# A fused channel attention and two expert layers: first block's inputs prepared earlier, GpSimd and VectorE in turns

### What does this kernel compute?

```python
# q, k, v: (6016, 256) f32; w_in: (256, 2048), w_out: (2048, 256), twice
qn = q / (norm(q, axis=0) + 1e-6);  kn = k / (norm(k, axis=0) + 1e-6)
s = kn.T @ qn / tau                       # 256 x 256
a = softmax(s, axis=-1)                   # row sum + 1e-9
x = v @ a
h = x @ w_in1;   x = (h * clip(h + 3, 0, 6) / 6) @ w_out1
h = x @ w_in2;   x = (relu(h) ** 2) @ w_out2
```

### Which lines change?

The first block's x gets its own plan. `load_v(0)` signals its two token halves separately. `w_in1` quarter 0 is loaded ahead of v, quarters 2 and 3 behind the last norm sum, and they have buffers of their own. VectorE turns the first half of v before the norms and the second behind them, and makes all four combinations of x; ScalarE makes the seven high parts in the order `X0_HI`, spread from the norms to the folds; the low parts are dealt to GpSimd (`X0_LO_POOL`) and VectorE (`X0_LO_DVE`), with semaphores that let the two take turns. GpSimd makes `w_in1_lo` in between, and its later list is ordered anew. The last pair of tiles is scored row half by row half, and VectorE waits for the first half alone ahead of scaling it. The fold waits for `att_T_lo` only ahead of the matmuls that read it, and the first group waits for two, four and six of its weights in place of all six. In the diff, declarations of semaphores and the renumbered waits of the later blocks (their count of `x_lo_ready` no longer holds the first block's seven) are cut.

```diff
+X0_HI = (0, 3, 5, 1, 2, 4, 6)
+X0_LO_POOL = (0, 3, 5)
+X0_LO_DVE = (1, 2, 4, 6)
...
         w_out1_raw = at(116, "w_out1_raw", [P, NF, C], F32)
-        w_in1_raw = [at(kb, f"w_in1_raw{g}", [P, KC, BANK], F32) for g, kb in enumerate((124, 128, 108, 112))]
+        w_in1_raw = [at(kb, f"w_in1_raw{g}", [P, KC, BANK], F32) for g, kb in enumerate((124, 128, 132, 136))]
...
+                    landed = v0_loaded[t] if p == 0 else v_loaded
                     for a in range(QUAD):
-                        sp.dma_start(v_raw[a * SQ:(a + 1) * SQ, t, 0:width(p) // SQ, :], src[a]).then_inc(v_loaded, 16)
+                        sp.dma_start(v_raw[a * SQ:(a + 1) * SQ, t, 0:width(p) // SQ, :], src[a]).then_inc(landed, 16)
+            def load_w_in1(g):
+                sp.dma_start(w_in1_raw[g][:, :, :], w_in1_rows[g]).then_inc(w_in1_loaded[g], 16)
...
             sp.dma_start(tau_sb[:, :], tau.to_broadcast([P, 1])).then_inc(tau_loaded, 16)
+            load_w_in1(0)
             load_v(0)
-            for g in range(QUARTERS):
-                sp.dma_start(w_in1_raw[g][:, :, :], w_in1_rows[g]).then_inc(w_in1_loaded[g], 16)
-            sp.wait_ge(w_in1_lo_ready, QUARTERS)
+            load_w_in1(1)
+            sp.wait_ge(summed, len(loads))
+            load_w_in1(2)
+            load_w_in1(3)
+            sp.wait_ge(w_in1_lo_ready, 2)
...
-            def combine_x0(i, a, b):
-                pool.wait_ge(v_turned, 4)
-                pool.wait_ge(x_combined, i)
-                nc.gpsimd.tensor_tensor(xr[:, 4 + i, :], xr[:, a, :], xr[:, b, :], ALU.subtract).then_inc(x_combined, 1)
-            for g in range(3):
-                w_in1_low(g)
-            combine_x0(2, 2, 0)
+            def x0_low(at_):
+                i = X0_LO_POOL[at_]
+                pool.wait_ge(x_hi_ready, X0_HI.index(i) + 1)
+                nc.gpsimd.tensor_tensor(xs_lo[0][:, i, :], xr[:, RAW[i], :], xs_hi[0][:, i, :].bitcast(F32),
+                                        ALU.subtract).then_inc(x0_lo_by_pool, 1)
+            w_in1_low(0)
+            pool.wait_ge(diag_ready, KC)
+            x0_low(0)
+            pool.wait_ge(x_combined, 1)
+            w_in1_low(1)
+            x0_low(1)
+            pool.wait_ge(x_combined, 4)
+            pool.wait_ge(x0_lo_by_dve, 1)
+            w_in1_low(2)
             w_in1_low(3)
-            combine_x0(3, 3, 5)
-            for i in range(X_POOL, COMBOS):
-                pool.wait_ge(x_hi_ready, i + 1)
-                pool.wait_ge(x_lo_ready, i)
-                nc.gpsimd.tensor_tensor(xs_lo[0][:, i, :], xr[:, RAW[i], :], xs_hi[0][:, i, :].bitcast(F32),
-                                        ALU.subtract).then_inc(x_lo_ready, 1)
+            pool.wait_ge(x0_lo_by_dve, len(X0_LO_DVE))
+            x0_low(2)
...
+            def wi1_low(u):
+                wi_low(wr[u // 2][:, :, u % 2 * P:(u % 2 + 1) * P], u, u - 1)
             combine_w1(1)
-            for u in range(2, GROUPS):
-                if u % 2 == 0:
-                    for at_ in range(2 * u - 4, 2 * u):
-                        split_wo1(at_)
-                if u in (2, 3):
-                    combine_w1(u)
-                wi_low(wr[u // 2][:, :, u % 2 * P:(u % 2 + 1) * P], u, u - 1)
+            split_wo1(0)
+            split_wo1(1)
+            wi1_low(2)
+            split_wo1(2)
+            split_wo1(3)
+            combine_w1(2)
+            wi1_low(3)
+            split_wo1(4)
+            split_wo1(5)
+            wi1_low(4)
+            split_wo1(6)
+            split_wo1(7)
+            combine_w1(3)
+            wi1_low(5)
+            split_wo1(8)
+            split_wo1(9)
+            wi1_low(6)
+            split_wo1(10)
+            split_wo1(11)
+            wi1_low(7)
...
-            for at_, c in enumerate(order):
+            for at_, c in enumerate(order[:-1]):
...
                     sum_squares()
-                if at_ == SPREAD_AT:
-                    spread_inverse()
...
                             mm = nc.tensor.matmul(scores[:, m, 0:C], half_of(kk[:, 1, j, :], m),
-                                                  qq[:, 0, j, :], start=(t + j == 0),
-                                                  stop=(t + j == TILES - 1))
+                                                  qq[:, 0, j, :], start=(t + j == 0), stop=False)
                 mm.then_inc(scored, 1)
+            spread_inverse()
+            c = order[-1]
+            pe.wait_ge(qk_loaded[c], 32)
+            for m in range(KC):
+                for j in range(loads[c][1]):
+                    mm = nc.tensor.matmul(scores[:, m, 0:C], half_of(qk[c][:, 1, j, :], m), qk[c][:, 0, j, :],
+                                          start=False, stop=(j == loads[c][1] - 1))
+                mm.then_inc(scored if m == KC - 1 else first_half_scored, 1)
...
                 if g == 0:
+                    pe.wait_ge(att_T_hi_ready, m + 1)
+                for j in range(KC):
+                    for i, w in enumerate((w_in1_hi, w_in1_lo)):
+                        nc.tensor.matmul(fold_bank[g][m], att_T_hi[:, j, m * P:(m + 1) * P], w[:, g, j, :],
+                                         start=(j == 0 and i == 0), stop=False)
+                if g == 0:
                     pe.wait_ge(att_T_lo_ready, m + 1)
-                parts = [(att_T_hi, w_in1_hi), (att_T_hi, w_in1_lo), (att_T_lo, w_in1_hi)]
                 for j in range(KC):
-                    for i, (at_, w) in enumerate(parts):
-                        mm = nc.tensor.matmul(fold_bank[g][m], at_[:, j, m * P:(m + 1) * P], w[:, g, j, :],
-                                              start=(j == 0 and i == 0), stop=(j == KC - 1 and i == 2))
+                    mm = nc.tensor.matmul(fold_bank[g][m], att_T_lo[:, j, m * P:(m + 1) * P], w_in1_hi[:, g, j, :],
+                                          start=False, stop=(j == KC - 1))
...
                 def inputs(slot):
-                    if g == 0:
-                        pe.wait_ge(x_lo_ready, COMBOS * s + slot + 1)
-                if s == 0 and g < 2:
+                    if g == 0 and s > 0:
+                        pe.wait_ge(x_lo_ready, COMBOS * (s - 1) + slot + 1)
+                    elif g == 0 and slot in X0_LO_POOL:
+                        pe.wait_ge(x0_lo_by_pool, X0_LO_POOL.index(slot) + 1)
+                    elif g == 0:
+                        pe.wait_ge(x0_lo_by_dve, X0_LO_DVE.index(slot) + 1)
+                def first_weights(n):
+                    if G == 0:
+                        pe.wait_ge(wi_lo_ready, n)
+                if G == 1:
                     pe.wait_ge(wi_lo_ready, 6)
-                elif s % PAIRS == 0:
+                elif G > 1 and s % PAIRS == 0:
                     pe.wait_ge(wi_lo_ready, 3 * (s // PAIRS * GROUPS + g + 1))
+                first_weights(2)
...
                     pe.wait_ge(p5_ready, G)
+                first_weights(4)
...
                     contract(C21, 0, G - 1)
+                first_weights(6)
...
+                if s == 0 and RAW[i] in (1, 3):
+                    act.wait_ge(v_turned, 2)
+                elif s < PAIRS:
...
+            split_w_in1(0)
+            split_x(0, X0_HI[0])
...
             nc.scalar.activation(early_exp[:, :], ones[:, 0:1], ACT.Exp)
-            split_w_in1(0)
+            split_x(0, X0_HI[1])
...
             split_w_in1(1)
+            split_x(0, X0_HI[2])
...
                                      ACT.Copy).then_inc(att_T_hi_ready, 1)
+            split_x(0, X0_HI[3])
             split_w_in1(2)
-            split_x(0, 0)
-            split_x(0, 1)
-            split_w_in1(3)
...
                                  scale=inv_sum[:, 0:1]).then_inc(w0_hi_ready, 1)
-            split_x(0, 2)
+            split_w_in1(3)
+            split_x(0, X0_HI[4])
...
                                  scale=inv_sum[:, 1:2]).then_inc(w0_hi_ready, 1)
-            split_x(0, 3)
+            split_x(0, X0_HI[5])
...
             nc.scalar.activation(wi_hi[:, 0, S1:S4 + 1, :], wr[0][:, 4:8, :], ACT.Copy).then_inc(w0_hi_ready, 1)
-            split_x(0, 4)
...
             read_fold(1)
-            split_x(0, 5)
+            split_x(0, X0_HI[6])
             read_fold(2)
-            split_x(0, 6)
...
                         read_fold(3)
-                    if 3 <= k < 8:
+                    if k in (1, 2):
+                        split_wi1(k + 1)
+                    if 4 <= k < 8:
...
                     split_gated(C22, G - 1)
-                if G == 1:
-                    split_wi1(2)
...
...
                 n = width(p)
-                dve.wait_ge(v_loaded, V_LOAD * (p + 1))
-                if p > 0:
-                    dve.wait_ge(x_lo_ready, COMBOS * p)
+                if p == 0:
+                    dve.wait_ge(v0_loaded[t], QUAD * 16)
+                else:
+                    dve.wait_ge(v_loaded, V_LOAD * p)
+                    wait_xr_free(p)
...
+                i = X0_LO_DVE[at_]
```

(74 more changed lines are left out.)

### What did one profiled run look like?

One profiled execution on the slowest core, in us unless ns is written; L12 is line 12 of the kernel. 1 busy time (PEld: TensorE's weight loads), 2 busy tenths in 40 slices (PEclk: granted clock), 3 DMA queues, 4 the chain that ended last, 5 costly groups with the idle time before them and its releaser, 6 DMA issues.

```text
span 1042.5 us, 13632 instructions
## 1 busy us (share of the span) xinstructions
PE 1028.5 (99%) x4640; PEld 863.7 (83%) x4640; DVE 784.8 (75%) x1199; ACT 668.5 (64%) x1125; POOL 152.1 (15%) x176
## 2 busy tenths in 40 slices
PE   9989999999999999999999999999999999999997
PEld 8867788888888888888998878888888888888997
DVE  6787877877877877877867687787787777777765
ACT  7766666756666666666766666665666665565654
POOL 4489600000000000100155630000000000000000
PEclk9999999999999999999999999999999999999999
DMA  9821100101101101111012201002003003100101
GB/s 341 254 81 41 42 15 27 41 1 41 41 1 41 36 1 41 30 41 41 1 41 82 76 11 41 1 15 67 1 1 80 1 1 76 41 1 1 41 1 36
DMA packets 71718, 46.24 MB, mean 44 GB/s; under 512 B 51424, under 2 KB 60896, under 8 KB 71648
## 3 DMA queue, kind: packets, MB, share of 16 engines
q1 hardware_dynamic: 69792, 44.91, 14.6%
q10 hardware_dynamic: 1856, 0.46, 0.2%
HBM read 33.03 MB, written 12.32 MB: 44 GB/s over the span
## 4 chain that ended last, share of the span: by engine, by line
PE 86%; POOL 6%; DMA 3%; DVE 2%; issue 1%; SPq 1%; ACT 1%; POOLq 0%; DVEq 0%; ACTq 0%
PE acc L546 15%; PE acc L550 15%; PE acc L547 15%; PE bank_bc L523 7%; PE bank_bc L524 7%; PE bank_bc L525 7%; PE acc L489 4%; PE bank_a L524 4%; PE bank_a L525 4%; PE bank_a L523 4%; POOL wi_lo L385 2%; PE bank_e L525 2%; PE bank_e L523 2%; PE bank_e L524 2%; DMA wo_raw<-w_out_dram 1%; DMA wu<-w_in_dram 1%
## 5 line engine op out<-in xcount | busy, mean ns | idle before, releaser
L966 DVE TENSOR_TENSOR gated_lo<-gated,gated_hi 128x512 fp32r<-128x512 f32 (+1 forms) x384 | 270.9, 707 | 115.0 <-ACT gated_hi L744 114.7
L550 PE MATMUL acc<-gated_lo,wo_hi 128*128 128x512 f32 (+1 forms) x768 | 296.4, 386 | 0.2 <-DVE gated_lo L966 0.2
L546 PE MATMUL acc<-gated_hi,wo_lo 128*128 128x512 f32 (+1 forms) x768 | 296.2, 386 | 0.0
L547 PE MATMUL acc<-gated_hi,wo_hi 128*128 128x512 f32 (+1 forms) x768 | 296.1, 386 | 0.0
L744 ACT ACTIVATE gated_hi<-gated 128x512 fp32r<-128x512 f32 (+1 forms) x384 | 235.9, 615 | 30.5 <-PE acc L550 27.1
L550 PEld LDWEIGHTS acc<-gated_lo,wo_hi 128*128 128x128 f32 x768 | 144.2, 188 | 28.0 <-DVE gated_lo L966 0.9
L546 PEld LDWEIGHTS acc<-gated_hi,wo_lo 128*128 128x128 f32 x768 | 144.2, 188 | 27.0
L547 PEld LDWEIGHTS acc<-gated_hi,wo_hi 128*128 128x128 f32 x768 | 144.2, 188 | 26.9
L523 PE MATMUL bank_bc<-xs_hi,wi_hi 128*128 128x512 f32 (+1 forms) x384 | 149.6, 390 | 3.4 <-DVE bank_bc L978 2.3
L524 PE MATMUL bank_bc<-xs_lo,wi_hi 128*128 128x512 f32 (+1 forms) x384 | 148.2, 386 | 0.0
L525 PE MATMUL bank_bc<-xs_hi,wi_lo 128*128 128x512 f32 (+1 forms) x384 | 148.1, 386 | 0.0
(11 more groups left out here) (127 smaller groups left out, 1352.5 us busy)
## 6 DMA issues: line engine op xcount, KB each, us to landing
qk<-q_dram SPq DMA_DIRECT2D x23, 256.0 KB, 7.4
qk<-k_dram SPq DMA_DIRECT2D x23, 256.0 KB, 8.1
v_raw<-v_dram SPq DMA_DIRECT2D x40, 128.0 KB, 3.1
y_dram<-y_sb SPq DMA_DIRECT2D x10, 512.0 KB, 2.7
xr<-y_dram SPq DMA_DIRECT2D x10, 512.0 KB, 4.9
out_dram<-out_sb SPq DMA_DIRECT2D x40, 128.0 KB, 2.8
w_in_raw<-w_in_dram SPq DMA_DIRECT2D x4, 512.0 KB, 6.7
w_out_raw<-w_out_dram SPq DMA_DIRECT2D x1, 2048.0 KB, 8.2
```

Source lines behind the costliest of these rows:

```text
L546: nc.tensor.matmul(to, wo_lo[:, f, cols], gated_hi[:, tile, 0:n], start=(upper and g == 0), stop=False)
L547: nc.tensor.matmul(to, wo_hi[:, f, cols], gated_hi[:, tile, 0:n], start=False, stop=False)
L550: mm = nc.tensor.matmul(to, wo_hi[:, f, cols], gated_lo[:, tile, 0:n], start=False, stop=(not upper and g == GROUPS - 1))
L966: nc.vector.tensor_tensor(gated_lo[:, tile, 0:n], gated[:, tile, 0:n], gated_hi[:, tile, 0:n].bitcast(F32), ALU.subtract) \
```

### What were the times without the change?

| | |
|---|---|
| median of 3 runs | 1043.2 us |
| time of the profiled execution | 1044.31 us |
| its span | 1042.5 us |
| TensorE matmul busy | 1028.5 us (99%) |
| VectorE, ScalarE, GpSimd busy | 784.8, 668.5, 152.1 us |
| chain that ended last, by engine | TensorE 86%, GpSimd 6%, DMA 3%, VectorE 2%, issue 1% |
| TensorE busy, 0 to 41 us | 39.26 us |
| 41 to 50 us | 8.22 us |
| 50 to 57 us | 6.88 us |
| 57 to 62 us | 2.66 us |
| 80 to 90 us | 10.00 us |
| 100 to 130 us | 29.63 us |
| 130 to 1030 us | 898.49 us |
| 1030 to 1042.5 us | 7.06 us |

### Did it help?

New time over old: 0.9959, so close to no change.

| | before | after |
|---|---|---|
| median of 6 runs | 1042.22 us (1041.54 to 1043.74) | 1038.45 us (1037.65 to 1039.7) |
| profiled execution | 1044.31 us, span 1042.5 us | 1037.65 us, span 1035.9 us |

The ratio is 0.9959, with a 95% interval of 0.9949 to 0.9970: 3 to 5 us faster. A second comparison on another chip gave 1038.4 us (5 runs) against 1043.43 us (17 runs), ratio 0.9950 (0.9937 to 0.9963). The two profiled spans lie 6.6 us apart, more than the medians: the profiled execution of before took longer than any of its six timed ones. Two profiled executions of the changed kernel itself lie up to 1.25 us apart in these rows (the second one is described under the first experiment), so a difference of less than that between two kernels' rows shows a place and not a size.

What follows compares the result with a forecast made beforehand. Before 100 us the first block's preparation was taken to bound the kernel, with TensorE full behind it. Gains of 1.0 + 2.3 + 1.7 + 0.7 = 5.7 us, less about 0.3 us, gave 1037.8 us, 8 in 10 within 1035.4 to 1041.2 us.

Steps and rivals of the forecast that it cites:

- The softmax: First block, scaling of the scores: first row half there about 0.9 us earlier, rest of the softmax follows; about 1.0 us gained.
- The wait ahead of the first product: TensorE's 2.34 us idle until 61.67 us: taking turns and waiting for two weights only lets the product follow the folds; 2.3 us.
- The dip of the clock behind that wait: Granted clock of 0.79 over 8 us behind TensorE's idle time: should mostly go with the wait; about 1.7 us gained.
- GpSimd's list and the wait for v's second block: Low weights ending at 89.86 us, v's second block behind them: list ends earlier, two low parts made in softmax; 0.7 us.
- The norms: First block, VectorE: its transposes stand ahead of the norms; about 0.3 us lost.
- The way to slower: v's first half lands late, VectorE stands still before the norms, idle TensorE's clock falls across softmax and folds: 1046 us; slower: 0.05.

Runs made afterwards that it cites:

- the first experiment: The changed kernel run once more, with nothing altered, beside runs of the kernel before on another chip: 1038.4 us for 1043.43 us.

### Why was the prediction right?

The forecast was 1037.8 us, within 1035.4 to 1041.2 us, and faster; measured were 1038.45 us, 3 to 5 us faster than before. The direction, the place and the main mechanism, the two engines in turns, were right. That the sum came so near is in part luck: of its terms one was much larger than forecast and one nearly nothing, and its premise, that each microsecond by which TensorE's products start earlier counts whole, did not hold by itself: with one turn alone, TensorE's first products came about 2 us earlier and the kernel was no faster, since TensorE then waited for GpSimd.

The main cause is that VectorE makes its combinations of x and their first low part while GpSimd waits, where before both engines worked on operations with two SBUF inputs at once and VectorE, ahead of the first product, was held up. With GpSimd's two waits for VectorE taken out of the changed kernel, and all else left, it took 1042.16 us in place of 1038.4 us, while the kernel before took 1043.43 us on the same chip: 3.8 of the 5.0 us are gone, about three quarters. In that kernel three combinations of x took VectorE 4.56 us in place of 2.07, a low part 2.88 us in place of 0.68, and TensorE stood still 2.32 us ahead of the first product. One collision stays in the changed kernel: two low parts of the weights take VectorE 2.52 us at 56.91 us, behind the point that the first product waits for.

- The softmax, said to gain 1.0 us by scoring the last tiles row half by row half. VectorE's scaling of the scores started at 46.99 in place of 47.42 us, only 0.43 us earlier, because transposes of v and a combination of x now stand ahead of it; the first matmul of the folds came 0.79 us earlier (50.10 for 50.89 us). Without the row halves the changed kernel took 1039.05 us in place of 1038.4 us, 0.65 us, with intervals that overlap. The term was sized somewhat too large.
- The wait ahead of the first product, 2.3 us, by turns and by waiting for two weights only. The wait is gone, 2.34 us before and none after. The turns did most of it: with the wait for all six weights put back, TensorE stood still for 0.48 us there, and the kernel took no longer that could be measured (1038.08 us, ratio 0.9957, beside 0.9959 and 0.9950 for the change). And a turn does not work as a single step: with one wait for VectorE added to GpSimd's list in the kernel before, its first product also came at 59.31 in place of 61.67 us, but the kernel took 1042.96 us against 1042.11 us. The collision moved to the next operations, where two low parts took 4.59 us. Even so the product behind VectorE's seed, its addition in the middle of the first group, came 1.96 us earlier (65.88 for 67.84 us); then TensorE stood still for 1.95 us until GpSimd's first low part of `w_out1` was there at 72.07 us. GpSimd's list was a second limit, right behind the first.
- The dip of the clock behind that wait, 1.7 us. This term was mis-sized: the runs show next to nothing for it in the kernel's time, where 1.7 us were counted. In the changed kernel the dip is gone, and the product behind the first group's seed came 4.56 us earlier in one profiled execution and 3.31 us in another, where about 5 us were forecast. But when the same idle time in the kernel without turns was filled with matmuls of no use, the clock stayed at 1.00, the product behind the seed came 0.8 us earlier, and by 95 us the kernel stood where it had stood without the filler (95.29 and 95.25 us); its ratio to before was 0.9985 for 0.9987, each within about 0.0009, which alone would allow 1 us. TensorE then stood still for 0.60 us until GpSimd's first low part of `w_out1` ended at 70.63 us, 0.06 us from where it ended without the filler, so in that kernel the slow matmuls had been hidden behind GpSimd's list. That was the kernel without turns. For the kernel before it is argued from its profile: the chain that ended last runs from 62.97 to 89.86 us through GpSimd's list and then through the load of v up to 97.6 us, past the slow matmuls; and over three chips its executions with a mean clock of 0.999 or more were 0.7 us faster, 0.85 us slower and 0.7 us slower than the others, by their medians. The sum came out near all the same, since missing turns cost 3.8 us and not only the 2.3 us of the wait: VectorE's later operations, up to the seed, and with them GpSimd's, were late as well.
- GpSimd's list and the wait for v's second block, 0.7 us. Its list mattered more than as a term of its own: the low weights that the load of v waits for end at 81.97 in place of 89.86 us, and its first low part of `w_out1` at 67.68 in place of 71.62 us, without which the earlier products would have stood still as above. How much of the 5.0 us that is, apart from the turns, no run shows. The wait for v is gone (TensorE's work from 90 to 100 us went from 8.82 to 9.95 us), but ScalarE's high weights for the third group, put ahead of most of the first group's ramps (its steps of the activation function), open a gap from 70 to 80 us (9.72 us of work before, 9.01 us after). With GpSimd's later list and ScalarE's places for those weights as before, the changed kernel took 1039.58 us in place of 1038.4 us: 1.2 us, with the intervals overlapping, so it may be less or nothing.
- The norms, 0.3 us lost. The square root came 0.6 us later (43.70 for 43.10 us) behind ScalarE's first high part. It cost nothing that could be measured: with the root first the kernel took 1038.15 us and a ratio of 0.9962. VectorE has v's second half to turn ahead of the scaling, and its load ends at 45.02 us in the changed kernel and 45.37 us in that one, later than the root is needed.
- The way to slower, v's first half landing so late that TensorE idles: VectorE did wait 1.41 us for it, until 41.82 us, but TensorE had the norms' matmuls and eight of the scores' to do meanwhile, up to 44.63 us.

The Trainium skill, in "SBUF — State Buffer", section "Who interferes with whom", says that a VectorE instruction with two SBUF inputs contends with a GpSimd instruction that reads SBUF, and that the one that comes second stands still for the whole of the other. The traces agree: in the kernel before, GpSimd's low part ran from 51.78 to 54.19 us, and VectorE's pair of combinations, begun at 51.12 us, ended at 54.73 us, 0.54 us behind it, where one combination takes 0.69 us undisturbed. The same page says that a VectorE instruction with at most one SBUF input, outside its two-port modes, does not contend; here `gated * bank_bc`, with one input in PSUM, took 0.69 us beside a busy GpSimd.

What stays open: how the 1.3 us that the turns leave of the gap divide between the row halves, the lists and the rest, since about 1 us of interval covers each; whether turns in the kernel before would pay with a shorter list of GpSimd alone, which no run tried; and why closing the gap from 70 to 80 us gives nothing. With ScalarE's high weights for the third group put back into the second group, as before the change, and two low parts of `w_out1` made earlier on GpSimd, that stretch had 9.89 us of work in place of 9.01 us, but the kernel took 1038.36 us, ratio 0.9962; its lead was gone by 114 us, with ScalarE standing still for 1.50 us behind GpSimd's last combination of weights.

### What carries over to other kernels?

Where VectorE and GpSimd share a stretch that another engine waits for, look for operations of one form with very different lengths in the profile (0.68 and 2.88 us here): that is a collision, and its price is the wait behind it, not the busy time. Order the two engines by semaphores over the whole stretch up to the next thing that the bounding engine waits for; one wait alone moved the collision here (1042.96 us against 1042.11 us before). Before counting an earlier start as a gain, look at what the other engines hand over next: here TensorE, 1.96 us earlier, stood still for 1.95 us for GpSimd. And a stretch at the lower clock is worth its time only if the matmuls in it set the pace: fill the idle time ahead of it in a trial before counting it.

### What did the runs show of the hardware?

One form of instruction took two lengths, by where its inputs lay. In the changed kernel, with GpSimd busy on operations that read SBUF both times, `scalar_tensor_tensor` took 0.69 us with one input in PSUM (`bank_bc`) and 1.50 us with both in SBUF (`gated` and `h`):

```profile
69.39 0.69 DVE L1032 SCALAR_TENSOR_TENSOR gated<-gated,bank_bc 128x512 f32<-128x512 f32 x1 [0.50 <-ACT gated L793]
...
70.71 1.50 DVE L1032 SCALAR_TENSOR_TENSOR gated<-gated,h 128x512 f32<-128x512 f32 x1
```

VectorE lost more than GpSimd where the two ran freely: 2.49 us on three combinations and 2.20 us on a low part, against 0.93 us on GpSimd's pair of low weight quarters. Where VectorE's operation was the later one, it ended about 0.55 us behind GpSimd's: 54.73 us behind 54.19 us in the kernel before, and 57.60 us behind 57.04 us in the changed kernel without turns.
